# Attention and a two-layer MLP on one core: chunk 1's first products placed directly behind chunk 0's

**Trace summary.** How to read it: one execution, slowest core, us unless ns; L and a number is a source line. 1 busy time by engine, 2 the same in 40 slices (tenths; PEclk the granted TensorE clock), 3 DMA queues, 4 the chain that set the end, 5 groups by cost and what they waited for, 6 DMA issues and landing times.

```text
span 944.9 us, 14614 instructions
## 1 busy us (share of the span) xinstructions
PE 937.0 (99%) x5384; PEld 804.7 (85%) x5384; DVE 522.9 (55%) x1130; ACT 386.7 (41%) x860; POOL 299.4 (32%) x408
## 2 busy tenths in 40 slices
PE   8999999999999999999999999999999999999998
PEld 7888877787778777877788889999999999999997
DVE  5776755675657556665345335454654455644443
ACT  4677634453435434443323323232433233523222
POOL 5899338653554355434828100000000000000000
PEclk9999999999999999999999999999999999999999
DMA  8555695895788764888437976434363434353431
GB/s 250 162 152 165 184 314 173 247 320 169 224 271 276 227 195 138 274 267 277 172 126 274 388 288 204 130 105 134 103 195 106 133 104 130 109 193 104 130 101 67
DMA packets 60774, 179.08 MB, mean 190 GB/s; under 512 B 7072, under 2 KB 8608, under 8 KB 54816
## 3 DMA queue, kind: packets, MB, share of 16 engines
q1 hardware_dynamic: 60272, 177.50, 59.0%
q10 hardware_dynamic: 432, 0.66, 0.2%
HBM read 130.02 MB, written 44.56 MB: 185 GB/s over the span
## 4 chain that ended last, share of the span: by engine, by line
PE 96%; DVE 2%; ACT 1%; DMA 0%; issue 0%; ACTq 0%
PE ps_y L982 21%; PE ps_y L1040 13%; PE ps_h L965 7%; PE ps_a L1041 7%; PE ps_h L967 6%; PE ps_h L966 6%; PE ps_a L944 5%; PE ps_a L932 4%; PE ps_a L1013 4%; PE ps_a L1016 3%; PE ps_a L1015 3%; PE ps_h L1013 3%; PE ps_h L1016 3%; PE ps_h L1015 3%; PE ps_a L912 2%; PE ps_a L914 2%
## 5 line engine op out<-in xcount | busy, mean ns | idle before, releaser
L982 PE MATMUL ps_y<-g_hi,w_hl 128*128 128x512 f32 (+1 forms) x640 | 189.3, 378 | 0.0
L1040 PE MATMUL ps_y<-o_hi,w_out 128*128 128x512 f32 x368 | 139.9, 391 | 0.0
L982 PEld LDWEIGHTS ps_y<-g_hi,w_hl 128*128 128x128 f32 x640 | 112.1, 189 | 16.3
L982 PE MATMUL ps_y<-g_lo,w_hl 128*128 128x512 f32 (+1 forms) x320 | 118.4, 370 | 0.0
L1176 ACT ACTIVATE g_f<-ps_h 128x512 f32<-128x512 f32 (+1 forms) x71 | 40.8, 574 | 188.7 <-PE ps_h L967 188.7
L965 PE MATMUL ps_h<-x_hi,w_hl 128*128 128x512 f32 (+1 forms) x284 | 111.4, 392 | 0.0
L1403 DVE SCALAR_TENSOR_TENSOR g_f<-g_f,ps_h 128x512 f32<-128x512 f32 x63 | 43.3, 688 | 118.9 <-ACT g_f L1176 118.4
L967 PE MATMUL ps_h<-x_lo,w_hl 128*128 128x512 f32 (+1 forms) x284 | 107.7, 379 | 0.0
L966 PE MATMUL ps_h<-x_hi,w_hl 128*128 128x512 f32 (+1 forms) x284 | 107.2, 378 | 0.0
L1041 PE MATMUL ps_a<-o_hi,w_out 128*128 128x256 f32 x368 | 103.0, 280 | 0.0
L1157 ACT ACTIVATE p_sb<-ps_a,nmax 128x512 f32<-128x512 f32 (+4 forms) x128 | 72.3, 571 | 67.9 <-DVE nmax L1367 66.4
(11 more groups left out here) (161 smaller groups left out, 1926.6 us busy)
## 6 DMA issues: line engine op xcount, KB each, us to landing
w_form<-f_split SPq DMA_DIRECT2D x168, 256.0 KB, 2.7
w_hl<-w_split SPq DMA_DIRECT2D x30, 1024.0 KB, 7.0
w_raw<-w_chunks SPq DMA_DIRECT2D x42, 512.0 KB, 5.3
w_split<-w_hl SPq DMA_DIRECT2D x16, 1024.0 KB, 7.5
f_split<-stage SPq DMA_DIRECT2D x24, 512.0 KB, 5.2
o_split<-stage SPq DMA_DIRECT2D x16, 512.0 KB, 4.5
w_out<-o_split SPq DMA_DIRECT2D x16, 512.0 KB, 7.2
k_raw<-kT SPq DMA_DIRECT2D x28, 288.0 KB, 6.1
```

The lines of the kernel that those rows point to most:

```text
L982: last = nc.tensor.matmul(bank_y(t, k), lhs, rhs, start=(part == 0 and f == 0 and (t > 0 or k % 2 == 0)), stop=(part == 2 and f == NF - 1) ...
L1040: nc.tensor.matmul(y_main(k), lhs, rhs[:, h, 0:512], start=begin, stop=end, skip_group_check=True)
```

**Old kernel.**

| what | value |
|---|---|
| time, median of 3 runs | 945.64 us |
| span of the profiled execution | 944.9 us |
| TensorE (PE) busy | 937.0 us, 99% |
| VectorE (DVE) busy | 522.9 us, 55% |
| ScalarE (ACT) busy | 386.7 us, 41% |
| GpSimd (POOL) busy | 299.4 us, 32% |
| chain that ended last, share on PE | 96% |

**Reference program.**

```python
# q, k, v: 4 x 8 heads x 576 x 64; attention is masked by blocks of 64
scores = np.matmul(q, k.transpose(0, 1, 3, 2)) / np.sqrt(D)
scores = np.where(pos[:, None] // 64 >= pos[None, :] // 64, scores, -1e9)
attn = exp(scores - max); attn = attn / (sum(attn) + 1e-9)
x = np.matmul(attn, v)                      # as 2304 tokens x 512
h = x @ w_in                                # 512 x 2048
x = (h * sigmoid(h)) @ w_out                # 2048 x 512
h = x @ w2_in
return (h * sigmoid(1.702 * h)) @ w2_out
```

**Change tried.** Chunk 1's hidden products move from places 0 to 3 to places -4 to -1, directly behind those of chunk 0. Job 0's units 1 to 3 move from places -2, 4, 9 to 0, 6, 11; its batches from 7, 10, 13, 16, 21, 22 to 8, 12, 15, 18, 22, 23; the maxima, exponentials, multiplies and copies of these go with them. Unit 0 and the values of job 0 stay. Job 1's preparation (high, low and masked parts of its keys and queries) moves by two places; on GpSimd job 1's low parts of the keys then come behind the split of chunk 4 instead of ahead of it. The number and the size of all instructions stay.

```diff
--- before.py
+++ after.py
@@ -121,6 +121,8 @@
 START = list(START_AT) + [START_AT[FIRST] + 2 * NF * n for n in range(1, JOBS - FIRST)]
 UNIT_AT = ((-1, 5, 11, 16), (0, 7, 13, 19))
 BATCH_AT = ((14, 17, 20, 23, 28, 29), (9, 13, 18, 20, 27, 30))
+UNIT_AT_0 = (-1, 7, 13, 18)
+BATCH_AT_0 = (15, 19, 22, 25, 29, 30)
 PV_AT = (35, 32)
 
 MAX_AFTER = (0, 2)
@@ -152,8 +154,16 @@
     return sum(by_act(i, j) == act for i in range(n + 1) for j in range(NBATCH))
 
 
-UNIT = {START[n] + UNIT_AT[late(n)][u]: (n, u) for n in range(JOBS) for u in range(len(UNITS))}
-BATCH = {START[n] + BATCH_AT[late(n)][b]: (n, b) for n in range(JOBS) for b in range(NBATCH)}
+def unit_at(n):
+    return UNIT_AT[late(n)] if n else UNIT_AT_0
+
+
+def batch_at(n):
+    return BATCH_AT[late(n)] if n else BATCH_AT_0
+
+
+UNIT = {START[n] + unit_at(n)[u]: (n, u) for n in range(JOBS) for u in range(len(UNITS))}
+BATCH = {START[n] + batch_at(n)[b]: (n, b) for n in range(JOBS) for b in range(NBATCH)}
 VALUE = {START[n] + PV_AT[late(n)]: n for n in range(JOBS)}
 MAXIMA = {p + MAX_AFTER[late(n)]: (n, u) for p, (n, u) in UNIT.items()}
 EXPS = [{p + EXP_AFTER[late(n)][i]: (n, UNITS[u][i]) for p, (n, u) in UNIT.items()} for i in range(2)]
@@ -162,9 +172,15 @@
 TAKE = {p + TAKE_AFTER[late(n)]: (n, b) for p, (n, b) in BATCH.items()}
 SPLIT = [{p + SPLIT_AFTER[late(n)][i]: n for p, n in VALUE.items()} for i in range(2)]
 LOAD = [{START[n] + p[late(n)]: n for n in range(2, JOBS)} for p in LOAD_AT]
-MASKED = [{START[n] + PREP_AT[0][8] + i: n for n in range(1, FIRST)} for i in range(2)]
+
+
+def prep_at(n, i):
+    return START[n] + PREP_AT[late(n)][i] + (2 if n == 1 else 0)
+
+
+MASKED = [{prep_at(n, 8) + i: n for n in range(1, FIRST)} for i in range(2)]
 COPY = {START[n] + PREP_AT[1][8]: n for n in range(FIRST, JOBS)}
-PREP = [{START[n] + PREP_AT[late(n)][i]: n for n in range(1, JOBS)} for i in range(len(PREP_AT[0]))]
+PREP = [{prep_at(n, i): n for n in range(1, JOBS)} for i in range(len(PREP_AT[0]))]
 
 
 def other(c):
@@ -1081,9 +1097,11 @@
                         transposes(*BATCH[place])
                     if place in VALUE:
                         values(VALUE[place])
-                    if i < NK:
-                        if c + 1 < NCHUNK:
-                            hidden(c + 1, (0, 2, 1, 3)[i] if c < 0 else i)
+                    if c < 0:
+                        hidden(i // NK, (0, 2, 1, 3)[i] if i < NK else i - NK)
+                    elif i < NK:
+                        if 0 < c < NCHUNK - 1:
+                            hidden(c + 1, i)
                     elif 0 <= c < NCHUNK - 2:
                         for part in range(3):
                             output(c, 3 * (i - NK) + part)
```

**After the run.** New time over old: 1.0047, so close to no change.

The kernel after took 950.41 us (median of 5 runs, 949.39 to 951.82), the kernel before 945.64 us (945.13 to 947.56) in the same comparison: a ratio of 1.0047 (95% interval 1.0037 to 1.0058), so slower by 0.47%. The range of the prediction ended at 948.4 us.

A forecast was written before the change was run, and what follows sets the result against it. The prediction took TensorE as the bound: waits of 3.25 us against 2.2 add 1.05 us to 945.64, with the low clock's 1.7 us lost again, plus 0.2 us for worse fits: 946.9 us, range 944.2 to 948.4.

The forecast's parts named there:

- 1.05 us of waits: TensorE's predicted idle: 0.45 + 0.8 + 1.7 + 0.3 = 3.25 us against 2.2 before, so 1.05 us more.
- an unlikely way to 948.2 us: Low clock comes and job 1's keys, behind chunk 4 on GpSimd, arrive 1.3 us late; slower by over 0.2%: 0.25.
- 0.3 us for job 1's second exponential: Later on, this exponential waits for a last batch standing one place nearer, predicted at 0.3 us.
- TensorE bounds this stretch.: From 24 us on TensorE has no idle that matters; only its idle and clock before about 32 us change the end.
- The filled wait: TensorE's 2.20 us wait, 21.2 to 23.40, for job 0's first two exponentials, to be filled by chunk 1's products.
- the 3.9 us that the prediction called lost: TensorE's loss before the change: 2.20 us waiting for exponentials plus 1.7 us of low clock from 24 to 28 us.
- a low clock that would come again: 2.5 us of TensorE idle within 3.4 us should draw the low clock, losing 1.7 us again, a little later.
- The remaining wait for chunk 1's weights: GpSimd has chunk 1 split at 21.64, so 0.45 us of TensorE's first wait remain.
- the split scores at 23.4: Chunk 1's products end near 23.3, where the exponentials end, so job 0's split scores still start at 23.4.
- the three VectorE tasks ahead of the maxima: First multiply (0.8 us), low half of g (0.4 us) and second multiply (0.3 us) now precede the maxima.
- the wait for unit 2: Maxima start near 25.5, the second exponential ends near 27.7, and TensorE idles another 1.7 us.
- The wait before the outputs: Chunk 0's outputs on TensorE start near 25.3, after 0.8 us of idle.

**Why the prediction was wrong.**

**The main cause.** The time was lost by the move of job 1's preparation by two places, which the prediction hardly looked at, and not by the reordering around job 0 on which its sum rested. With only that preparation moved the kernel took 949.53 us (948.2 on average in its runs with the clock at 1.000 throughout); with everything else moved and the preparation put back it took 946.49; with all tables moved but chunk 1's products left in place 950.5; with the products alone moved 945.88. The kernel before took 946.0 to 946.2 us beside these, and 945.64 beside the kernel after (950.41). The move puts the second low part of job 1's queries on VectorE behind the gate of chunk 3. The gate waits for a tanh, and the tanh stands behind an exponential of job 1, which comes behind job 0's last batch of transposes and, within 0.1 us of it, behind three more moved tasks of the preparation on ScalarE. Idle time on TensorE before job 1's split scores: 1.84 us, and their start went from 39.96 to 41.97. Putting back the two low parts of the queries alone gained 2.6 us (947.8).

**The step that failed first: the preparation.** The prediction added up 1.05 us of waits, went through the order of VectorE's queue for job 0, but for job 1 it priced only GpSimd's low parts of the keys, as an unlikely way to 948.2 us. These came in time: they ended at 39.04. The low parts of the queries moved in the same diff, and the same reading of the queue, place 21, gate before queries, would have shown them behind a gate that stands behind a wait. The prediction allowed 0.3 us for job 1's second exponential, one link of this very chain, and nothing for the query parts behind it; the wait was 1.84 us.

**"TensorE bounds this stretch."** It did not. TensorE had no idle time from 24 us on because its own delay just covered the others'. When it came earlier, it waited at the next place: 1.23 us at job 1's first scores, for ScalarE's last part of the preparation (0.47 us with the preparation put back), and at job 4's first scores for queries whose load is issued behind a wait for GpSimd. In the kernel before GpSimd had no gap over 1 us from 16 to 88 us and so paces that load; two extra copies on it, 1.3 us, made that kernel 1.0 us slower (947.08).

The issue of job 4's queries in the timeline of the DMA queue, in the kernel before:

```profile
88.22 1.11 SPq L539 DMA_DIRECT2D q_raw<-qT  x2
```

and in the kernel after, with ScalarE, which waited for them, and GpSimd's waits further up:

```profile
90.44 1.11 SPq L555 DMA_DIRECT2D q_raw<-qT  x2
...
98.45 0.52 ACT L1159 ACTIVATE q_twice<-q_raw 128x384 fp32r<-128x384 f32 x1 [2.61 <-DMA q_raw<-qT]
...
54.90 3.00 POOL L738 TENSOR_TENSOR k_both<-k_raw,k_both 64x576 fp32r<-64x576 f32 x2 [1.77 <-ACT k_both L1149]
...
72.94 2.98 POOL L738 TENSOR_TENSOR k_both<-k_next,k_both 64x576 fp32r<-64x576 f32 x2 [1.00 <-ACT k_both L1149]
```

GpSimd waited 1.77 and 1.00 us (0.17 and 0.18 before) for keys of jobs 2 and 3 that the late TensorE held up, so the load was issued 2.2 us later, and ScalarE had them 8.0 us after the issue (98.45) against 5.7 before: TensorE waited 1.72 us. Loading these queries six places earlier gave 1.55 us back (948.86). Why the transfer took longer stays open; in the other kernels that load the queries at this place, ScalarE started on them 5.65 to 8.9 us behind the issue.

**The filled wait gave no gain.** The kernel before reached job 4's scores 0.5 us after their queries were ready. With chunk 1's products alone moved, job 2's first scores came 0.9 us nearer to job 0's split scores and job 4's not at all. With the queries also loaded earlier that kernel took 945.33 us, ratio 0.9991 (0.9982 to 1.0000), but the early queries alone gave 945.36 us. So at most 0.1% is to be had by both together, not the 3.9 us that the prediction called lost, and none of it is shown to come from the filled wait. Extra matmuls in the wait, which kept the clock full, left the time at 945.82 us.

**The clock.** The prediction added 1.7 us for a low clock that would come again. In the profiled execution of the kernel after it stayed at 1.00 throughout; with job 4's queries early, the same program up to 80 us, it was 0.85 from 24 to 28 us, 0.72 from 28 to 32 us and 0.59 from 44 to 48 us. The kernel before showed 0.58 from 24 to 28 us after 2.20 us of idle, and in another execution of that stretch full clock after 1.67 us. So it is a matter of the single execution. How often it falls is not: a mean granted clock below 1.000 shows in 48 of the 123 runs of the kernels that keep the wait before job 0's split scores whole, in 10 of the 72 in which chunk 1's products fill it, and in none of the 11 with the extra matmuls. Nor did the 1.7 us reach the end: of 84 runs of the kernel before beside these kernels, the 30 at 0.998 averaged 946.7 us and the 54 at 1.000 averaged 946.0. The prediction counted it in both kernels, each time at its full 1.7 us. The page "TensorE: Matmul & The Clock Gate" of the Trainium skill, in "What's actually happening", says that the chip's measure of activity runs freely and does not start with the kernel, so that the moment of a change varies from run to run. The traces agree in so far as the clock fell in some executions of a program and not in others.

**What held.** The remaining wait for chunk 1's weights (0.45 predicted, 0.78 measured), the split scores at 23.4, the three VectorE tasks ahead of the maxima, and the wait for unit 2 (1.7 predicted, 1.37 measured). The wait before the outputs (0.8) was absent in the profiled execution, since the gate ran 0.65 us earlier; in two other executions with the same start it was 0.57 and 0.58 us. The direction held too, for the most part by another cause.

**Open.** With the preparation put back and job 4's queries early, the moved units and batches seem to cost about 1 us (946.3 against 945.33 us, intervals that overlap); which of the two was not separated. With the batches put back alone the kernel took 950.05 us, no different from the kernel after.

**What to carry to other kernels.**

When a diff moves a group of tasks by a constant, go through the queue of every engine for every task of the group and ask what it now stands behind, and what that one waits for; the small task that passes a blocking one is the costly one. An engine with 99% busy time is not the pace of a stretch until the slack of the others at the next meeting points is known: here ScalarE and GpSimd had 0.1 to 0.5 us. A wait that is filled upstream of such a point moves to it, and a wait that is added upstream is paid twice where it also delays a chain without gaps.

**What the runs showed of the hardware.**

VectorE's low parts of the queries (64 x 384, two inputs from on-chip memory) take longer while GpSimd works. In the kernel before a pair of them took 1.01 us with GpSimd idle and 1.55 us (37.67) beside its subtraction of weights:

```profile
117.68 1.01 DVE L1356 SCALAR_TENSOR_TENSOR q_mask<-q_raw,q_twice 64x384 fp32r<-64x384 f32 x2
...
119.97 1.29 POOL L751 CAST w_hl<-w_raw 128x512 fp32r<-128x512 f32 x2 [3.43 <-DMA w_raw<-w_chunks]
```

In the kernel after the first low part of job 1 alone took 1.61 us beside GpSimd's subtraction of the keys (36.08 to 39.04), and the second 0.53 us, although GpSimd was subtracting weights (40.68 to 44.14); with job 0's batches put back the second took 1.06 us, again beside the subtraction of weights. With only the preparation moved the first took 1.68 us and the second 0.93. The "GPSIMD Engine Reference" of the Trainium skill, section "Key points", says that GpSimd shares its access to this memory with VectorE and contends with instructions that have two such inputs. The trace agrees, with up to a factor of three, and shows that an overlap need not cost anything. The 1.61 us cost nothing here, as the gate behind it waited longer. Elsewhere it did: VectorE's subtraction of job 0's keys (64 x 576) took 1.29 and 1.21 us in the profiled execution before and 0.75 and 0.83 in the one after, each time beside GpSimd's split of chunk 1, and this is why the gate ran 0.65 us earlier after. Nothing in the programs differs up to there, so how the two collide also changes from one execution to the next.
